# The token mix of three batches between the steps of block 1's last tile

## The chip, the core and the metric

The kernel runs on one core of one Trainium2 chip. The metric is the device time of one execution in microseconds (us). Before the change it is 862.94 us, the median of three runs (862.87 to 863.96); less is better.

## The reference, cut to what matters

```python
x = attention(q, k, v, f_logit)                   # gated linear attention, [4, 768, 384]
x = x + relu(layer_norm(x) @ w_ch1) @ w_ch2       # block 1, hidden width 1536
h = relu(x.transpose(0, 2, 1) @ w_tok1) @ w_tok2  # block 2, token mix: 768 tokens -> 256 -> 768
u = x + h.transpose(0, 2, 1)
return u + relu(u @ m_ch1) @ m_ch2                # block 2, channel mix
```

The token mix of a batch needs all 768 tokens of that batch after block 1, and no other batch. Block 2's channel mix of a token needs that token after the mix.

## The kernel before, in words

All matrices are fp32. Each operand is split into a high part in the fast fp32r format (written by ScalarE) and a low part, the rest (written by VectorE), and a product is three matmuls: high by high, high by low, low by high.

The tokens are worked on in tiles of 384 (half a batch). Block 1 is tiles n = 0 to 7, block 2's channel mix is tiles n = 8 to 15. A tile has NF = 12 steps, counted on over all tiles as t = 12 n + f; step 84 is the first of the last tile of block 1 and step 95 its last. In step t TensorE runs `up` (nine matmuls of 384 columns, `L917` to `L919`) for hidden piece t + 1 (in block 2, t + 2) and `down` (nine, `L932` to `L934`) for piece t. Between them ScalarE writes `hid_hi` (`L465`) and VectorE `hid_lo` (`L669`). `block_input` transposes the next tile's input on TensorE (`L905`), then ScalarE and VectorE write `act_hi` and `act_lo`; in block 1 the layer norm on VectorE (`L650`) goes before it. `residual` adds the accumulators to x (`L683`).

The token mix has 24 token tiles of 128, t = 6 b + c. `split_tile` writes `xs_hi` (ScalarE, `L478`) and `xs_lo` (VectorE, `L688`) of one; `mix_in` is six matmuls for each (`L962` to `L964`, 36 for a batch); the gate makes `g_hi` (`L492`) and `g_lo` (`L701`) of the result; `mix_out` is six matmuls for a token tile (`L977` to `L979`), and VectorE adds each result to x (`L708`). Before the change all four batches of it stand between block 1 and block 2, in the order in 0, in 1, out 0, in 2, out 1, in 3, out 2, out 3.

The weights come in 14 pieces of 768 KB through two stage buffers, each split by ScalarE (`L419`) and VectorE (`L551`). Pieces 6 and 7 are the mix's own, 8 to 10 block 2's `w1` and 11 to 13 its `w2`. The load of piece g waits until VectorE is through with piece g - 2.

The order on each engine is the order in which its function here issues the work. Each engine works its own list in order and waits for the others by semaphores alone. PSUM has eight banks: `ring` is banks 0 to 2 (attention, and the mix), `hid_banks` is 3 and 4 (up and the inputs of block 1), `acc` is 5 to 7. `bank_uses` says which bank a result gets and which earlier user must be read out first (`bank_free`).

Of the kernel before, what the change touches and what calls it, by code (L numbers as in the profile page):

```python
# [5 lines left out]
ALU = mybir.AluOpType  # L6
# [73 lines left out]

def bank_uses():
    at, before, held = {}, {}, {}
    n_banks, count = 2, 0

    def use(name):
        nonlocal count
        i = count % n_banks
        count += 1
        at[name], before[name] = i, held.get(i)
        held[i] = name  # L90

    for k in range(KD):
        use(("in", 0, k))
    use(("up", 0))
    for n in range(HALVES):
        for f in range(NF):
            if (t := n * NF + f + 1) < HALVES * NF:
                use(("up", t))
            if n + 1 < HALVES and 0 <= f - INPUT_AT < KD:
                use(("in", n + 1, f - INPUT_AT))  # L100
    for t in range(TILES):
        use(("out", t))
    for k in range(KD):
        use(("in", HALVES, k))
    n_banks, count = 5, 0
    for n in range(HALVES, 2 * HALVES):
        if n == HALVES:
            use(("up", n * NF))
            use(("up", n * NF + 1))
        for f in range(NF):  # L110
            if (t := n * NF + f + 2) < 2 * HALVES * NF:
                use(("up", t))
            if n + 1 < 2 * HALVES and 0 <= f - INPUT2_AT < KD:
                use(("in", n + 1, f - INPUT2_AT))
    return at, before
# [5 lines left out]
def build_program(nc, q_t, k_t, f_t, v_n, v_t, g_ln, w_ch1, w_ch2, w_tok1, w_tok2, m_ch1, m_ch2,  # L121
# [9 lines left out]
    with base:  # L131
# [47 lines left out]
        hid_banks2 = hid_banks + ring  # L179

# [219 lines left out]
        def _(engine):  # L400
# [79 lines left out]
            def mix_in(r, b):  # L480
                banks = ring if b % 2 == 0 else acc
                for c in range(NC):
                    if b * NC + c + 2 < TILES:
                        split_tile(r, b * NC + c + 2)
                    t = b * NC + c
                    if t % 3 == 2 and t // 3 < 2 * KD:
                        split_weight(r, 2 * KD + 2 + t // 3)
                for k in range(KT):
                    ac.wait_ge(s_mixed[k], n_tile(r, b * NC + NC - 1))
                    if b >= 2:  # L490
                        ac.wait_ge(s_mo, n_tile(r, (b - 2) * NC + NC - 1))
                    engine.activation(g_hi[:, b % 2, k, :], banks[k][:, 0:DIM], ACT.Relu).then_inc(s_g_hi)  # L492

            def body(r):
# [3 lines left out]
                for n in range(HALVES):  # L498
                    for f in range(NF):
                        if (t := n * NF + f + 1) < HALVES * NF:  # L500
                            up(r, t)
                        if r == 0:
                            stages(PLAN.get(n * NF + f, ()))
                        if r == 0 and n == 0 and f in (1, 3):
                            split_weight(0, 4 + f // 2)
                        if n + 1 < HALVES and 0 <= f - INPUT_AT < KD:
                            block_input(r, n + 1, f - INPUT_AT)
                        if n + 1 == HALVES and f in (2, 5):
                            split_weight(r, 2 * KD + f // 3)
                        if n + 1 == HALVES and f in (7, 9):  # L510
                            split_tile(r, f // 9)
                for b in range(B):
                    mix_in(r, b)
                for k in range(KD):
                    block_input(r, HALVES, k)
                up(r, HALVES * NF)
                up(r, HALVES * NF + 1)
                for n in range(HALVES, 2 * HALVES):
                    for f in range(NF):
                        if (t := n * NF + f + 2) < 2 * HALVES * NF:  # L520
                            up(r, t)
                        if n + 1 < 2 * HALVES and 0 <= f - INPUT2_AT < KD:
                            block_input(r, n + 1, f - INPUT2_AT)

# [20 lines left out]
        def _(engine):  # L545
# [145 lines left out]
            def mix_in(r, b):  # L691
                banks = ring if b % 2 == 0 else acc
                for c in range(NC):
                    t = b * NC + c
                    if t + 2 < TILES:
                        split_tile(r, t + 2)
                    if t % 3 == 2 and t // 3 < 2 * KD:
                        split_weight(r, 2 * KD + 2 + t // 3)
                for k in range(KT):
                    ve.wait_ge(s_g_hi, n_g(r, b, k))  # L700
                    engine.scalar_tensor_tensor(g_lo[:, b % 2, k, :], banks[k][:, 0:DIM], 0.0,  # L701
                                                g_hi[:, b % 2, k, :].bitcast(F32), ALU.max, ALU.subtract).then_inc(s_g)

            def mix_out(r, b):
                for c in range(NC):
                    t = b * NC + c
                    ve.wait_ge(s_mo, n_tile(r, t))
                    engine.tensor_tensor(x[:, b, c, :], hid_banks[BANK_AT["out", t]][:, 0:DIM], x[:, b, c, :],  # L708
                                         ALU.add).then_inc(s_xm)

            def body(r):
# [5 lines left out]
                for n in range(HALVES):  # L717
                    for f in range(NF):
# [6 lines left out]
                        if n + 1 == HALVES and f in (2, 5):  # L725
                            split_weight(r, 2 * KD + f // 3)
# [12 lines left out]
                        if n + 1 == HALVES and f in (7, 9):  # L739
                            split_tile(r, f // 9)  # L740
                    residual(r, n)
                mix_in(r, 0)
                for b in range(B):
                    if b + 1 < B:
                        mix_in(r, b + 1)
                    mix_out(r, b)
                for k in range(KD):
                    block_input(r, HALVES, k)
                up(r, HALVES * NF)
                up(r, HALVES * NF + 1)  # L750
                for n in range(HALVES, 2 * HALVES):
                    for f in range(NF):
                        if (t := n * NF + f + 2) < 2 * HALVES * NF:
                            up(r, t)
                        if n + 1 < 2 * HALVES and 0 <= f - INPUT2_AT < KD:
                            block_input(r, n + 1, f - INPUT2_AT)
                    residual(r, n)
# [52 lines left out]
        def _(engine):  # L810
# [67 lines left out]
            def bank_free(r, use):  # L878
                before = BANK_BEFORE[use]
                if before is None:  # L880
                    return
# [4 lines left out]
                if before[0] == "out":  # L886
                    te.wait_ge(s_xm, n_tile(r, before[1]))
# [52 lines left out]
            def acc_free(r, n, j):  # L940
                if n == HALVES:
                    te.wait_ge(s_g, n_g(r, B - 1))
# [3 lines left out]
            def mix_in(r, b):  # L946
                banks = ring if b % 2 == 0 else acc
                for c in range(NC):
                    t = b * NC + c
                    i = t % HC  # L950
                    te.wait_ge(s_xs, n_tile(r, t))
                    te.wait_ge(s_wlo, n_w(r, 2 * KD))
                    for k in range(KT):
                        if c == 0 and b >= 2:
                            te.wait_ge(s_g, n_g(r, b - 2))
                        elif c == 0 and b == 1:
                            te.wait_ge(s_res, n_res(r, HALVES - 1))
                        elif c == 0:
                            te.wait_ge(s_x, ITEMS)
                        cols = slice(k * P, (k + 1) * P)  # L960
                        dst = banks[k][:, 0:DIM]
                        engine.matmul(dst, t1_hi[:, c, cols], xs_hi[:, i, :], start=c == 0, stop=False)  # L962
                        engine.matmul(dst, t1_hi[:, c, cols], xs_lo[:, i, :], start=False, stop=False)
                        engine.matmul(dst, t1_lo[:, c, cols], xs_hi[:, i, :], start=False,  # L964
                                      stop=c == NC - 1).then_inc(s_mixed[k])

            def mix_out(r, b):
# [3 lines left out]
                for c in range(NC):  # L971
                    t = b * NC + c
                    dst = hid_banks[BANK_AT["out", t]][:, 0:DIM]
                    cols = slice(c * P, (c + 1) * P)
                    bank_free(r, ("out", t))
                    for k in range(KT):
                        engine.matmul(dst, t2_hi[:, k, cols], g_hi[:, s, k, :], start=k == 0, stop=False)  # L977
                        engine.matmul(dst, t2_hi[:, k, cols], g_lo[:, s, k, :], start=False, stop=False)
                        m = engine.matmul(dst, t2_lo[:, k, cols], g_hi[:, s, k, :], start=False, stop=k == KT - 1)  # L979
                    m.then_inc(s_mo)  # L980

            def body(r):
# [3 lines left out]
                for n in range(HALVES):  # L986
                    for f in range(NF):
                        if (t := n * NF + f + 1) < HALVES * NF:
                            up(r, t)
                        if r == 0:  # L990
                            stages(PLAN.get(n * NF + f, ()))
                        down(r, n * NF + f)
                        if n + 1 < HALVES and 0 <= f - INPUT_AT < KD:
                            block_input(r, n + 1, f - INPUT_AT)
                mix_in(r, 0)
                for b in range(B):
                    if b + 1 < B:
                        mix_in(r, b + 1)
                    mix_out(r, b)
                for k in range(KD):  # L1000
                    block_input(r, HALVES, k)
# [79 lines left out]
```

## Time and profile before

| | |
|---|---|
| median of three runs | 862.94 us (862.87 to 863.96) |
| the profiled execution | 864.13 us, its span 862.3 us |
| TensorE matmuls | 804.1 us busy, 93% of the span |
| VectorE | 421.9 us, 49% |
| ScalarE | 207.6 us, 24% |
| GpSimd | 40.1 us, 5% |

The profiled execution is one execution of the program, taken by the hardware profiler; the span is the time from its first to its last instruction. TensorE's matmuls are pipelined: one of 384 columns is listed as 0.33 us, and the next starts 0.17 us after it, so time on TensorE is read from the starts of successive matmuls. A value in square brackets at the end of a timeline row is the idle time of that engine before the row and what ended it.

### The profile page before, as it was taken

To read this page: it belongs to the slowest core of one execution; us is meant where nothing else is said; L and a number is where in the kernel's file an instruction comes from. 1 tells how busy PE (TensorE), PEld (TensorE's weight loads), DVE (VectorE), ACT (ScalarE), POOL (GpSimd) and SP (SyncE) were. 2 spreads that over 40 slices of the span, in tenths; PEclk is the share of its full clock that TensorE was granted. 3 is DMA by queue.
4 is the path that set the end of the run, shared out by engine and by line. 5 is a ranking of instruction groups with operands and counts; after the bars stand their busy time and mean duration, and the time that the engine had idled before them with its cause. 6 is when DMAs were issued, how large, how long until landed. Compare 5 with 4: busy or idle time off the path is not lost.

```text
span 862.3 us, 13068 instructions
## 1 busy us (share of the span) xinstructions
PE 804.1 (93%) x5472; PEld 759.8 (88%) x5472; DVE 421.9 (49%) x872; ACT 207.6 (24%) x415; POOL 40.1 (5%) x48
## 2 busy tenths in 40 slices
PE   1759999999999999999999989999999999999996
PEld 1648899898898888989899979899999999999996
DVE  6949775765757657665243575322223222222221
ACT  2313232222222222222222451121212122121210
POOL 1101110100001000000000000000000000000000
PEclk9759999999999999999999999999999999999999
DMA  7441212122121221130001130000000000000000
GB/s 202 152 119 54 73 32 63 32 63 62 32 64 32 63 63 32 42 126 1 1 1 50 56 116 1 1 1 28 1 28 21 7 29 1 29 1 28 0 29 31
DMA packets 34257, 38.01 MB, mean 44 GB/s; under 512 B 15248, under 2 KB 33168, under 8 KB 34192
## 3 DMA queue, kind: packets, MB, share of 16 engines
q1 hardware_dynamic: 34192, 37.11, 14.2%
q8 instruction: 45, 0.74, 0.4%
q14 instruction: 20, 0.16, 0.1%
HBM read 32.38 MB, written 4.72 MB: 43 GB/s over the span
## 4 chain that ended last, share of the span: by engine, by line
PE 86%; DVE 5%; issue 3%; DMA 2%; ACT 2%; SPq 1%; POOL 0%; DVEq 0%; POOLq 0%
PE bank L932 13%; PE bank L917 12%; PE bank L919 12%; PE bank L918 12%; PE bank L934 11%; PE bank L933 11%; PE bank L858 2%; PE bank L865 2%; PE bank L837 2%; PE bank L905 2%; PE bank L874 1%; DVE w_lo L551 1%; PE bank L848 1%; DMA fs<-in_f_t 1%; DVE inv L567 1%
## 5 line engine op out<-in xcount | busy, mean ns | idle before, releaser
L669 DVE SCALAR_TENSOR_TENSOR hid_lo<-bank,hid_hi 128x384 fp32r<-128x384 f32 x192 | 106.7, 556 | 329.3 <-ACT hid_hi L465 329.2
L465 ACT ACTIVATE hid_hi<-bank 128x384 fp32r<-128x384 f32 x192 | 94.3, 491 | 446.1 <-PE bank L919 446.1
L932 PE MATMUL bank<-w_hi,hid_hi 128*128 128x384 f32 x576 | 200.2, 348 | 0.0
L917 PE MATMUL bank<-act_hi,w_hi 128*128 128x384 f32 x576 | 197.6, 343 | 2.5 <-DVE act_lo L661 1.4
L919 PE MATMUL bank<-act_hi,w_lo 128*128 128x384 f32 x576 | 194.0, 337 | 0.0
L918 PE MATMUL bank<-act_lo,w_hi 128*128 128x384 f32 x576 | 193.4, 336 | 0.0
L934 PE MATMUL bank<-w_hi,hid_lo 128*128 128x384 f32 x576 | 192.8, 335 | 0.0
L933 PE MATMUL bank<-w_lo,hid_hi 128*128 128x384 f32 x576 | 192.7, 335 | 0.0
L932 PEld LDWEIGHTS bank<-w_hi,hid_hi 128*128 128x128 f32 x576 | 108.1, 188 | 6.4 <-issue 3.1
L917 PEld LDWEIGHTS bank<-act_hi,w_hi 128*128 128x128 f32 x576 | 109.0, 189 | 3.1 <-DVE act_lo L661 1.7
L918 PEld LDWEIGHTS bank<-act_lo,w_hi 128*128 128x128 f32 x576 | 109.2, 190 | 0.0
L919 PEld LDWEIGHTS bank<-act_hi,w_lo 128*128 128x128 f32 x576 | 108.8, 189 | 0.0
L933 PEld LDWEIGHTS bank<-w_lo,hid_hi 128*128 128x128 f32 x576 | 108.3, 188 | 0.0
L934 PEld LDWEIGHTS bank<-w_hi,hid_lo 128*128 128x128 f32 x576 | 108.1, 188 | 0.0
L567 DVE RECIPROCAL inv<-fs 112x128 f32<-112x128 f32 x96 | 85.6, 920 | 0.0
L361 POOL TENSOR_TENSOR qs<-qs,fs 112x384 f32<-112x384 f32 x32 | 32.3, 1010 | 263.1 <-DVE fs L559 246.9
L837 PE MATMUL bank<-qs,ks 48*128 48x128 f32 x384 | 32.7, 306 | 12.1 <-DVE sums L590 11.8
L837 PEld LDWEIGHTS bank<-qs,ks 48*128 48x128 f32 x384 | 26.2, 202 | 17.8 <-issue 14.2
L559 DVE TENSOR_TENSOR_SCAN fs<-fs,least 112x128 f32<-112x128 f32 x96 | 34.2, 411 | 8.0 <-ACT fs L406 8.0
L610 DVE TENSOR_TENSOR scores<-bank,mask 128x384 f32<-128x384 f32 x64 | 32.5, 550 | 0.5
L858 PE MATMUL bank<-scores,vs 128*64 128x128 f32 (+1 forms) x384 | 30.5, 298 | 0.0
L858 PEld LDWEIGHTS bank<-scores,vs 128*64 128x64 f32 (+1 forms) x384 | 22.1, 139 | 7.6 <-issue 7.2
(65 smaller groups left out, 632.1 us busy)
## 6 DMA issues: line engine op xcount, KB each, us to landing
fs<-in_f_t SPq DMA_DIRECT2D x32, 168.0 KB, 2.5
ks<-in_k_t SPq DMA_DIRECT2D x32, 168.0 KB, 2.6
qs<-in_q_t SPq DMA_DIRECT2D x32, 168.0 KB, 2.9
vs<-in_v_n SPq DMA_DIRECT2D x32, 144.0 KB, 3.2
stage<-in_w_ch SPq DMA_DIRECT2D x6, 768.0 KB, 4.9
stage<-in_m_ch SPq DMA_DIRECT2D x6, 768.0 KB, 4.4
out<-o_sb SPq DMA_DIRECT2D x24, 192.0 KB, 2.0
stage<-in_w_tok SPq DMA_DIRECT2D x2, 768.0 KB, 7.4
```

The costliest lines, as they stand in the source:

```text
L465: engine.activation(hid_hi[:, t % HID, :], src[:, 0:HT], ACT.Relu).then_inc(s_hid_hi)
L559: engine.tensor_tensor_scan(piece, piece, least[0:ROWS, :], 1.0, ALU.mult, ALU.max).then_inc(s_decay)
L567: engine.reciprocal(inv[:, m % 2, cols], fs[:, m % LR, cols]).then_inc(s_inv)
L669: engine.scalar_tensor_tensor(hid_lo[:, t % HID, :], src, 0.0, hid_hi[:, t % HID, :].bitcast(F32), ALU.max, ALU.subtract).then_inc(s_hid)
L837: t = engine.matmul(ring[1 + j][:, cols], ks[lo:hi, i, cols], qs[lo:hi, i, cols], start=True, stop=True)
L858: engine.matmul(ring[0][lo:lo + vhi - vlo, c * CH:(c + 1) * CH], vs[:, i, c, vlo:vhi], scores[:, (2 * m + j) % AR, c, :], start=c == 0, st ...
L917: engine.matmul(pb[:, 0:HT], w1_hi[:, k, cols], hi, start=k == 0, stop=False)
L918: engine.matmul(pb[:, 0:HT], w1_hi[:, k, cols], lo, start=False, stop=False)
L919: m = engine.matmul(pb[:, 0:HT], w1_lo[:, k, cols], hi, start=False, stop=k == KD - 1)
L932: engine.matmul(dst, hid_hi[:, i, cols], w2_hi[:, f, :], start=f == 0, stop=False)
L933: engine.matmul(dst, hid_hi[:, i, cols], w2_lo[:, f, :], start=False, stop=False)
L934: m = engine.matmul(dst, hid_lo[:, i, cols], w2_hi[:, f, :], start=False, stop=f == NF - 1)
```

## The change

The mix is no longer one block of work. `mix_plan` hands out its parts to steps: the splits of the first two token tiles to steps 82 and 83, in, gate and out of batches 0 and 1 and in and gate of batch 2 to steps 84 to 95 (out of batch 1 runs among in of batch 2), between a step's `up` and its `down` on TensorE. What is left (in of batch 3, out of batches 2 and 3) follows as `MIX_AFTER`, with the three transposes of block 2's first input ahead of out of batch 3. Weight piece 6 moves from step 86 to step 78, piece 7 from step 89 to 85, pieces 12 and 13 into steps 97 and 99 of block 2; 8 to 11 stay behind block 1. All of in now uses banks 0 and 1 (before, every second batch used `acc`), so in of a batch waits for the gate of the one before it. The twelve outs among the steps use bank 2 alone; the outs behind them go round banks 3, 4, 5, 6, 7 (before, 3 and 4).

```diff
+def mix_plan():
+    last = (HALVES - 1) * NF
+    plan = {last - 6: [("weight", 2 * KD)], last - 2: [("split", 0)], last - 1: [("split", 1)],
+            last + NF + 1: [("weight", 3 * KD + 3)], last + NF + 3: [("weight", 3 * KD + 4)]}
+
+    def into(b, c):
+        t = b * NC + c
+        return ([("split", t + 2)] if t + 2 < TILES else []) + [("in", b, c)]
+
+    tokens = [sum((into(0, c) for c in range(NC)), []) + [("gate", 0)]]
+    for b in (1, 2):
+        tokens.append(sum(([("out", b - 1, c)] + into(b, c) for c in range(NC)), []) + [("gate", b)])
+    for part, (begin, end) in zip(tokens, ((0, 3), (3, 7), (7, 12))):
+        for f in range(begin, end):
+            n = end - begin
+            plan[last + f] = part[len(part) * (f - begin) // n:len(part) * (f - begin + 1) // n]
+    plan[last + 1].append(("weight", 2 * KD + 1))
+    b, g = B - 1, 2 * KD + 2
+    after = into(b, 0) + [("weight", g)] + into(b, 1) + [("out", b - 1, 0)] + into(b, 2) + [("out", b - 1, 1)]
+    after += into(b, 3) + [("weight", g + 1)] + into(b, 4) + [("out", b - 1, 2)] + into(b, 5) + [("gate", b)]
+    after += [("weight", g + 2)] + [("out", b - 1, c) for c in range(3, NC)]
+    after += [("input", k) for k in range(KD)]
+    after += [("out", b, c) for c in range(NC)]
+    after.insert(len(after) - 2, ("weight", g + KD))
+    return plan, after
...
+            for what in MIX.get(n * NF + f, ()):
+                if what[0] == "out":
+                    use(what, 4)
+    all_five = itertools.cycle((0, 1, 5, 6, 7))
+    for what in MIX_AFTER:
+        if what[0] == "out":
+            use(what, next(all_five))
+        if what[0] == "input":
+            use(("in", HALVES, what[1]), 2 + what[1])
...
         hid_banks2 = hid_banks + ring
+        mix_banks = hid_banks2 + acc
...
+            def mix(r, at):
+                for what in at:
+                    if what[0] == "in":
+                        mix_in(r, *what[1:])
+                    if what[0] == "out":
+                        mix_out(r, *what[1:])
+                    if what[0] == "input":
+                        block_input(r, HALVES, what[1])
...
                         if r == 0:
                             stages(PLAN.get(n * NF + f, ()))
+                        mix(r, MIX.get(n * NF + f, ()))
                         down(r, n * NF + f)
```

ScalarE and VectorE have a `mix` of the same shape, with the splits and gates; it stands behind the step's `up` (`hid_hi`, `hid_lo`) and, on VectorE, ahead of the statistics, the layer norm and the residual.

VectorE before, step 78 of block 1 (`hid_lo` of hidden piece 79, then the last tile's layer norm; the number behind bank is the PSUM bank):

```order
L641 TENSOR_SCALAR rstd<-stat 128x3 [waits s_aggr]
L669 SCALAR_TENSOR_TENSOR hid_lo<-bank3,hid_hi 128x384 [waits s_hid_hi]
L650 TENSOR_SCALAR norm<-x,stat,rstd 128x384 [waits s_in,s_rstd]
L650 TENSOR_SCALAR norm<-x,stat,rstd 128x384 x2
L669 SCALAR_TENSOR_TENSOR hid_lo<-bank4,hid_hi 128x384 [waits s_hid_hi]
L661 SCALAR_TENSOR_TENSOR act_lo<-bank3,g_sb,act_hi 128x384 [waits s_act_hi]
```

VectorE with the change, the same place:

```order
L674 TENSOR_SCALAR rstd<-stat 128x3 [waits s_aggr]
L702 SCALAR_TENSOR_TENSOR hid_lo<-bank3,hid_hi 128x384 [waits s_hid_hi]
L584 TENSOR_TENSOR t1_lo<-stage,t1_hi 128x1536 [waits s_whi]
L683 TENSOR_SCALAR norm<-x,stat,rstd 128x384 [waits s_in,s_rstd]
L683 TENSOR_SCALAR norm<-x,stat,rstd 128x384 x2
L702 SCALAR_TENSOR_TENSOR hid_lo<-bank4,hid_hi 128x384 [waits s_hid_hi]
L694 SCALAR_TENSOR_TENSOR act_lo<-bank3,g_sb,act_hi 128x384 [waits s_act_hi]
```

The low part of weight piece 6 (`t1_lo`) stands between `hid_lo` of hidden piece 79 and the layer norm, which stands ahead of `hid_lo` of piece 80.

VectorE before, the end of the mix and the start of block 2 (`x<-bank` is the add of one out):

```order
L708 TENSOR_TENSOR x<-bank3,x 128x384 [waits s_mo]
L708 TENSOR_TENSOR x<-bank4,x 128x384 [waits s_mo]
L708 TENSOR_TENSOR x<-bank3,x 128x384 [waits s_mo]
L708 TENSOR_TENSOR x<-bank4,x 128x384 [waits s_mo]
L664 TENSOR_TENSOR act_lo<-bank3,act_hi 128x384 [waits s_act_hi]
L664 TENSOR_TENSOR act_lo<-bank4,act_hi 128x384 [waits s_act_hi]
L664 TENSOR_TENSOR act_lo<-bank3,act_hi 128x384 [waits s_act_hi]
L669 SCALAR_TENSOR_TENSOR hid_lo<-bank3,hid_hi 128x384 [waits s_hid_hi]
L669 SCALAR_TENSOR_TENSOR hid_lo<-bank4,hid_hi 128x384 [waits s_hid_hi]
```

VectorE with the change, the same place:

```order
L739 TENSOR_TENSOR x<-bank3,x 128x384 [waits s_mo]
L697 TENSOR_TENSOR act_lo<-bank0,act_hi 128x384 [waits s_act_hi]
L697 TENSOR_TENSOR act_lo<-bank1,act_hi 128x384 [waits s_act_hi]
L697 TENSOR_TENSOR act_lo<-bank2,act_hi 128x384 [waits s_act_hi]
L739 TENSOR_TENSOR x<-bank4,x 128x384 [waits s_mo]
L739 TENSOR_TENSOR x<-bank5,x 128x384 [waits s_mo]
L739 TENSOR_TENSOR x<-bank6,x 128x384 [waits s_mo]
L739 TENSOR_TENSOR x<-bank7,x 128x384 [waits s_mo]
L584 TENSOR_TENSOR w2_lo<-stage,w2_hi 128x1536 [waits s_whi]
L739 TENSOR_TENSOR x<-bank3,x 128x384 [waits s_mo]
L739 TENSOR_TENSOR x<-bank4,x 128x384 [waits s_mo]
L702 SCALAR_TENSOR_TENSOR hid_lo<-bank3,hid_hi 128x384 [waits s_hid_hi]
```

The input's `act_lo` moved ahead of batch 3's six adds, and the low part of piece 11 (`w2_lo`) stands ahead of the last two of them, whose banks 3 and 4 are those of block 2's first two `up`.

## Rows read from the trace of the kernel before

**Rows 1.** The page: busy time of an engine (share of the span); the chain that ended last.

```profile
PE 804.1 (93%) x5472; PEld 759.8 (88%) x5472; DVE 421.9 (49%) x872; ACT 207.6 (24%) x415; POOL 40.1 (5%) x48
PE 86%; DVE 5%; issue 3%; DMA 2%; ACT 2%; SPq 1%; POOL 0%; DVEq 0%; POOLq 0%
```

**Rows 2.** Busy time by stretch: length, PE, PEld, DVE, ACT, POOL, granted clock, DMA share, GB/s.

```profile
460.00:480.00 20.00, 20.00 (x117) 20.00 (x116) 7.30 (x9) 5.50 (x9) 0.00 (x0) 1.00 0.23 79
487.00:547.20 60.20, 53.11 (x298) 50.44 (x296) 40.49 (x65) 23.68 (x38) 0.00 (x0) 1.00 0.17 53
547.20:854.40 307.20, 307.19 (x1791) 306.15 (x1791) 75.95 (x140) 57.59 (x117) 0.00 (x0) 1.00 0.04 14
```

**Rows 3.** PE's waits, 430 to 560 us: us in total, times, longest.

```profile
PE bank L962 <- DVE xs_lo L688: 3.1, 4, 1.1
PE bank L977 <- DVE x L708: 2.2, 2, 1.6
PE bank L917 <- DVE act_lo L664: 1.2, 1, 1.2
```

**Rows 4.** Lines 962 and 977: count, duration in ns, first and last start.

```profile
L962 PE MATMUL bank<-xs_hi,t_hi x48: 334/334/444, 486.8 to 530.8; 128*128 128x384 f32 x48
L977 PE MATMUL bank<-g_hi,t_hi x48: 334/334/445, 502.1 to 543.3; 128*128 128x384 f32 x48
```

**Rows 5.** Timeline of PE, five places: start, us, line, operation, idle before.

```profile
437.39 0.49 PE L905 MATMUL bank<-ident,norm 128*128 128x128 f32 x3
437.64 0.42 PE L917 MATMUL bank<-act_hi,w_hi 128*128 128x384 f32 x1
...
449.34 0.33 PE L932 MATMUL bank<-w_hi,hid_hi 128*128 128x384 f32 x1
...
450.90 0.33 PE L917 MATMUL bank<-act_hi,w_hi 128*128 128x384 f32 x1
...
486.78 0.34 PE L962 MATMUL bank<-xs_hi,t_hi 128*128 128x384 f32 x1
...
520.77 0.44 PE L977 MATMUL bank<-g_hi,t_hi 128*128 128x384 f32 x1 [0.63 <-DVE x L708]
...
547.17 0.44 PE L917 MATMUL bank<-act_hi,w_hi 128*128 128x384 f32 x1 [1.17 <-DVE act_lo L664]
```

**Rows 6.** Timeline of DVE, the same columns.

```profile
433.43 0.56 DVE L669 SCALAR_TENSOR_TENSOR hid_lo<-bank,hid_hi 128x384 fp32r<-128x384 f32 x1 [0.92 <-ACT hid_hi L465]
433.91 1.25 DVE L650 TENSOR_SCALAR norm<-x,stat,rstd 128x384 f32<-128x384 f32 x3
...
450.06 0.56 DVE L669 SCALAR_TENSOR_TENSOR hid_lo<-bank,hid_hi 128x384 fp32r<-128x384 f32 x1 [2.56 <-ACT hid_hi L465]
...
459.42 0.56 DVE L669 SCALAR_TENSOR_TENSOR hid_lo<-bank,hid_hi 128x384 fp32r<-128x384 f32 x1 [2.56 <-ACT hid_hi L465]
460.80 1.76 DVE L551 TENSOR_TENSOR t_lo<-stage,t_hi 128x1536 fp32r<-128x1536 f32 x1 [0.82 <-ACT t_hi L419]
...
504.40 1.01 DVE L701 SCALAR_TENSOR_TENSOR g_lo<-bank,g_hi 128x384 fp32r<-128x384 f32 x2
505.33 1.01 DVE L708 TENSOR_TENSOR x<-bank,x 128x384 f32<-128x384 f32 x2
...
514.44 1.76 DVE L551 TENSOR_TENSOR w_lo<-stage,w_hi 128x1536 fp32r<-128x1536 f32 x1 [0.82 <-ACT w_hi L419]
516.12 1.49 DVE L688 TENSOR_TENSOR xs_lo<-x,xs_hi 128x384 fp32r<-128x384 f32 x3
...
546.56 0.56 DVE L664 TENSOR_TENSOR act_lo<-bank,act_hi 128x384 fp32r<-128x384 f32 x1 [0.29 <-ACT act_hi L456]
```

**Rows 7.** Timeline of ACT, the same columns.

```profile
449.53 0.49 ACT L465 ACTIVATE hid_hi<-bank 128x384 fp32r<-128x384 f32 x1 [2.63 <-PE bank L919]
...
512.94 1.47 ACT L419 ACTIVATE w_hi<-stage 128x1536 fp32r<-128x1536 f32 x1
```

**Rows 8.** The stage buffers: loads of weight pieces, from issue to landing.

```profile
DMA to landing us min/median/max: 4.2/4.7/9.8
```

More of the change, by code:

```diff
@@ L1 @@
+import itertools
 from contextlib import ExitStack
@@ L507, in body @@
                             block_input(r, n + 1, f - INPUT_AT)
[L508 to L515, printed above, removed]
+                        mix(r, MIX.get(n * NF + f, ()))
+                mix(r, MIX_AFTER)
                 up(r, HALVES * NF)
@@ L689, in split_tile, with mix @@
                                      ALU.subtract).then_inc(s_xs)
[L691 to L709, printed above, removed]
+            def mix(r, at):
+                for what in at:
+                    if what[0] == "weight":
+                        split_weight(r, what[1])
+                    if what[0] == "split":
+                        split_tile(r, what[1])
+                    if what[0] == "gate":
+                        b = what[1]
+                        for k in range(KT):
+                            ve.wait_ge(s_g_hi, n_g(r, b, k))
+                            engine.scalar_tensor_tensor(g_lo[:, b % 2, k, :], ring[k][:, 0:DIM], 0.0,
+                                                        g_hi[:, b % 2, k, :].bitcast(F32), ALU.max, ALU.subtract).then_inc(s_g)
+                    if what[0] == "out":
+                        b, c = what[1:]
+                        ve.wait_ge(s_mo, n_tile(r, b * NC + c))
+                        engine.tensor_tensor(x[:, b, c, :], mix_banks[BANK_AT[what]][:, 0:DIM], x[:, b, c, :],
+                                             ALU.add).then_inc(s_xm)
+                    if what[0] == "input":
+                        block_input(r, HALVES, what[1])
             def body(r):
@@ L738, in body @@
                                                  ALU.is_gt).then_inc(s_flag)
-                        if n + 1 == HALVES and f in (7, 9):
-                            split_tile(r, f // 9)
                     residual(r, n)
[L742 to L748, printed above, removed]
+                mix(r, MIX_AFTER)
                 up(r, HALVES * NF)
@@ L941, in acc_free @@
                 if n == HALVES:
-                    te.wait_ge(s_g, n_g(r, B - 1))
+                    te.wait_ge(s_xm, n_tile(r, TILES - 1))
                 elif n:
                     te.wait_ge(s_res, n_res(r, n - 1, j))
[L946 to L965, printed above, removed]
@@ L967, in mix_out, with mix, mix_in @@
-            def mix_out(r, b):
+            def mix(r, at):
+                for what in at:
+                    if what[0] == "in":
+                        mix_in(r, *what[1:])
+                    if what[0] == "out":
+                        mix_out(r, *what[1:])
+                    if what[0] == "input":
+                        block_input(r, HALVES, what[1])
+            def mix_in(r, b, c):
+                t = b * NC + c
+                i = t % HC
+                te.wait_ge(s_xs, n_tile(r, t))
+                te.wait_ge(s_wlo, n_w(r, 2 * KD))
+                if r == 0:
+                    te.wait_ge(s_x, ITEMS)
+                if b:
+                    te.wait_ge(s_g, n_g(r, b - 1))
+                for k in range(KT):
+                    cols = slice(k * P, (k + 1) * P)
+                    dst = ring[k][:, 0:DIM]
+                    engine.matmul(dst, t1_hi[:, c, cols], xs_hi[:, i, :], start=c == 0, stop=False)
+                    engine.matmul(dst, t1_hi[:, c, cols], xs_lo[:, i, :], start=False, stop=False)
+                    engine.matmul(dst, t1_lo[:, c, cols], xs_hi[:, i, :], start=False,
+                                  stop=c == NC - 1).then_inc(s_mixed[k])
@@ L970, in mix_out @@
                 te.wait_ge(s_wlo, n_w(r, 2 * KD + 1))
[L971 to L980, printed above, removed]
+                dst = mix_banks[BANK_AT["out", b, c]][:, 0:DIM]
+                cols = slice(c * P, (c + 1) * P)
+                if BANK_AT["out", b, c] >= 5:
+                    te.wait_ge(s_res, n_res(r, HALVES - 1))
+                bank_free(r, ("out", b, c))
+                for k in range(KT):
+                    engine.matmul(dst, t2_hi[:, k, cols], g_hi[:, s, k, :], start=k == 0, stop=False)
+                    engine.matmul(dst, t2_hi[:, k, cols], g_lo[:, s, k, :], start=False, stop=False)
+                    m = engine.matmul(dst, t2_lo[:, k, cols], g_hi[:, s, k, :], start=False, stop=k == KT - 1)
+                m.then_inc(s_mo)
             def body(r):
@@ L994, in body @@
                             block_input(r, n + 1, f - INPUT_AT)
[L995 to L1001, printed above, removed]
+                mix(r, MIX_AFTER)
                 up(r, HALVES * NF)
```

65 lines of the change are left out of this document (31 added, 34 removed).

## The prediction

> **What bounds the kernel now.** I read the busy times and the chain first: TensorE's matmuls take 93% of the span and TensorE is 86% of the chain that ended last [rows 1]. So a change gains only where TensorE waits, and the busy time by stretch says where. In block 1's last tile (460 to 480) and through block 2 (547.2 to 854.4) TensorE has no idle time; between them, in the token mix, it is busy 53.1 of 60.2 us while VectorE has 40.5 us of work [rows 2]. TensorE's waits there are for VectorE's lists: `xs_lo`, the adds of the outs, and `act_lo` of block 2's first input [rows 3]. The granted clock is 1.00 (2.4 GHz) in all three stretches [rows 2], so no clock is to be won back.
>
> How much waits, from starts: nine matmuls of 384 columns take 450.90 - 449.34 = 1.56 us, 0.1733 us each [rows 5]. The mix starts at 486.78 and block 2's first `up` at 547.17: 60.39 us. In it stand 48 x 3 matmuls of in and 48 x 3 of out [rows 4], 288 x 0.1733 = 49.9 us, and nine transposes; three take 437.64 - 437.39 = 0.25 us [rows 5], nine 0.75. So 60.39 - 50.7 = 9.7 us of the mix are waits and the slow starts behind them. This is all that the change can gain.
>
> **What moves into the last tile.** In for three batches and out for two are 5 x 36 = 180 matmuls. Nothing is removed: they cost 180 x 0.1733 = 31.2 us if no wait comes with them. I went through the twelve steps with these delays: a group's end on TensorE to ScalarE's start, 449.53 - 449.34 = 0.19; ScalarE's start to VectorE's, 450.06 - 449.53 = 0.53; VectorE's row 0.56; its end to TensorE, 547.17 - (546.56 + 0.56) = 0.05 [rows 5 to 7]. A first matmul after a wait is listed 0.44 instead of 0.33, so each wait costs 0.11 beyond itself [rows 5]. A step is now `up` 1.56, two or three groups of 1.04, `down` 1.56: 5.2 to 6.2 us instead of 3.12. `xs_lo` of a token tile is asked for at least two groups of in after it could be written. `g_lo` of a batch is ready 0.19 + 0.53 + 0.56 = 1.3 us after its last in, and `down` covers 1.56 of it. An out waits for bank 2: the add of the out before it needs 0.19 + 0.56 + 0.05 = 0.80 us, and between two outs stands at least one in (1.04). The work of VectorE per step is one `hid_lo`, two or three splits or adds and sometimes a gate, 0.47 each back to back (two `g_lo` from 504.40 to the next start at 505.33 [rows 6]), under 3 us of at least 5.2. Piece 7's split (1.76) falls in step 85, whose next use of VectorE by TensorE is 3 us later. Cost of waits: 0. The bounds: never below 0, and above, if VectorE is one operation late at the three places where only one in stands between two outs, 3 x (0.80 + 0.47 - 1.04 + 0.11) = 1.0 us.
>
> By the Trainium skill's Perfetto Trace Analysis, Optimizing Tensor Performance, independent matmul groups should rotate through different PSUM banks so that reading one out overlaps the next group; the change does the opposite for twelve outs. By that rule there would be a stall at each out (the third rival below); by the rows an in of 1.04 stands against 0.80.
>
> **What moves ahead of the tile.** Piece 6's split goes to step 78, between `hid_lo` of hidden piece 79 and the layer norm. `t_lo` starts 460.80 - 459.42 = 1.38 us after the `hid_lo` ahead of it, since ScalarE's part must come first [rows 6]. Here: 433.43 + 1.38 = 434.81, its successor 1.68 later (516.12 - 514.44) at 436.49, the norm's three operations (1.25 with their overlap) to 437.69, then `hid_lo` of piece 80 to 438.25. Before, the norm started at 433.91 [rows 6]. TensorE wants that `hid_lo` at 437.64, where `up` of piece 81 takes the bank that it reads [rows 5]. So `up` starts at 438.30, 0.65 us late. Nothing behind it can be made good, since TensorE is full from there on: cost 0.65. Bounds: 0.2 (if the norm's operations lie closer and the transposes hide part) and 1.7 (the whole of `t_lo`).
>
> **What is left between the blocks.** From the end of block 1's last `down`, as 0, TensorE has 3 x 36 = 108 matmuls and nine transposes: 18.7 + 0.75 = 19.5 us without waits. VectorE's list decides the rest. It comes from gate 2 at about -0.4 and does three residuals (0.47 each) to 1.0, `xs_lo` 20 to 1.5, piece 8 (1.68) to 3.2, then splits and adds as they come; `xs_lo` 21 is there at 3.7, wanted at 5.2; 22 at 4.7, wanted at 6.2; piece 9 from 6.3 to 8.0; `xs_lo` 23 at 6.3, wanted at 8.3. In of batch 3 ends at 9.36. ScalarE then does two gates, and piece 10 from 10.0 to 11.5 (1.47 [rows 7]). From here VectorE is the chain: piece 10 from 11.50 to 13.18, three adds, three `act_lo`, three adds at 0.47 to 17.4; the fourth add waits for its out, which ends at 17.39 on TensorE: 17.6 to 18.07; piece 11 to 19.75; the fifth add ends at 20.31. That add reads bank 3, which block 2's first `up` takes. TensorE is done at 19.5 and starts at 20.36: 0.9 us of wait. Piece 10's load can go out at 3.3 and lands 4.7 us later (median [rows 8]), 2 us ahead of its use; piece 11's at 8.1, 1 us ahead. Bounds of this part: 19.5, if no wait comes, and 22.0: nine of these operations at their full 0.56 add 0.8, and a load that lands after 9.8 us [rows 8] holds piece 10 up by 3.1 us, of which I take half as the bound's share, since later waits absorb some.
>
> Block 2's own 307.2 us have no idle time [rows 2] and keep their matmuls. Pieces 12 and 13 now fall in steps 97 and 99. There a step gives VectorE 3.12 us for a `hid_lo` and 1.76, the same as piece 6 had among the steps of 460 to 480, where TensorE did not wait [rows 2, 6]; `hid_lo` has five banks and more than a step of lead. Cost 0, and if that cover failed, at most 0.5 us each.
>
> **The sum.** Before 60.39. After 31.2 + 0.65 + 20.35 = 52.2. Gain 8.2 us. The profiled execution is 864.13 us (span 862.3 and 1.8 around it), so 855.9; it stands 1.19 above the median of 862.94, which gives 854.7. I put 0.1 on it for the thin margins: **854.8 us**, its own range 853.9 to 856.2.
>
> The rows give 0.1733 us for a matmul. The Trainium skill's TensorE: Matmul & The Clock Gate, Back-to-back issue gap, gives N/2.4 + 2.5 ns, 0.1625 for 384 columns; an estimate by it would make the 180 matmuls 29.3 us and the gain 2 us more. The measured pitch decides.
>
> **The rivals.**
> 1. All waits go: VectorE is fast enough at both ends and the norm's place costs nothing. Gain 9.7, 853.2 us. For it: the two waits forecast are each under 1 us. Against: both follow from a fixed order and measured durations. Chance 0.12.
> 2. The same mechanism with later operations: step 78 costs 1.2, the tile's thin places 1.0, the end 21.6. Gain 60.39 - 31.2 - 1.2 - 1.0 - 21.6 = 5.4, 857.5 us. For it: the places where 0.24 us is all that is left. Chance 0.20.
> 3. The single bank of the twelve outs stalls TensorE, the other side: if VectorE's in-order list (behind `hid_lo`, the splits, the gates) or bank 2 exposes the whole read-out each time, 12 x (0.80 + 0.11) = 10.9 us against 8.2 of gain: 2.7 slower, 865.6 us. It decides from 8.2 / 12 = 0.68 us a stall. Against it: an in or a `down` stands between all outs. Chance 0.04.
> 4. The change does not do what it says: the waits move into the steps, where `hid_lo` comes late, about as much as they were, 0.6 to 0.8 us a step: no change, 863. Against: before, a step leaves VectorE 12.7 of 20 us free [rows 2]. Chance 0.03.
>
> The forecast keeps 0.61. Less than 0.2% (1.7 us) is about what a measurement of this kernel can tell from no change. Faster by more: the forecast, 1 and 2, 0.93; within: 0.03; slower: 0.04. The range goes from 853.2 (rival 1) to 858.5 (rival 2, and the upper bounds above together: 1.05 + 1.0 + 1.65 = 3.7 on 854.8). It leaves out rivals 3 and 4 and the tails of 1 and 2, under 0.2.
>
> **What would show it.** TensorE without waits from step 84 to 95, these 12 steps 67.1 us long (before 35.9). One wait of some 0.5 to 0.7 us ahead of `up` in step 80 (hidden piece 81), for `hid_lo` of piece 80. Behind block 1 20.4 us to block 2's first `up`, which waits 0.8 to 0.9 us for an add (the fifth of batch 3). Wrong would be: waits of out's first matmuls for adds among the steps (rival 3), of `down` for `hid_lo` (rival 4), a gap for a `w_lo` whose load was late, or a block 2 longer than 307.2 us.

## The result

The changed kernel takes 853.95 us (median of four, 853.33 to 854.22) against 862.9 (861.82 to 863.96) for the kernel before on the same chip: ratio 0.9893, 95% interval 0.9879 to 0.9907. On a second chip it was 855.05 (six runs, 854.39 to 856.78) against 862.61: 0.9911 (0.9896 to 0.9926). Predicted were 854.8 us and a range of 853.2 to 858.5. The kernel is 1.0% faster.

The page of the changed kernel, the rows that answer to [rows 1] and, under them, the busy time by stretch (last tile, rest of the mix, block 2; columns as in [rows 2]):

```profile
PE 802.1 (94%) x5472; PEld 759.6 (89%) x5472; DVE 419.8 (49%) x872; ACT 207.6 (24%) x415; POOL 40.0 (5%) x48
PE 89%; DVE 4%; issue 3%; DMA 1%; ACT 1%; SPq 1%; POOL 0%; DVEq 0%; POOLq 0%
```

```profile
448.62:515.86 67.24, 67.24 (x389) 67.24 (x389) 28.36 (x55) 19.04 (x38) 0.38 (x1) 1.00 0.04 13
515.86:536.48 20.62, 19.92 (x118) 19.57 (x117) 17.65 (x28) 8.85 (x12) 0.00 (x0) 1.00 0.35 115
536.48:843.20 306.72, 306.72 (x1791) 305.82 (x1791) 79.74 (x143) 60.33 (x119) 0.00 (x0) 1.00 0.05 17
```

TensorE's matmuls are 94% of a shorter span and 89% of the chain. In the last tile (steps 84 to 95, 67.24 us for the 67.1 forecast) it is busy all the time, and VectorE has 28.4 us of work there; in what is left between the blocks it idles 0.70 us. That is its only named wait from 430 to 560 us, where [rows 3] had three large ones (us in total, times, longest):

```profile
PE bank L944 <- DVE x L739: 0.7, 1, 0.7
```

TensorE's timeline at the four places that the prediction counts from (columns as in [rows 5]; lines 932, 944, 961 and 994 are the transposes, `up`, `down` and in of this kernel):

```profile
434.44 0.73 PE L932 MATMUL bank<-ident,norm 128*128 128x128 f32 x3
435.31 0.45 PE L944 MATMUL bank<-act_hi,w_hi 128*128 128x384 f32 x1
...
515.68 0.34 PE L961 MATMUL bank<-w_hi,hid_lo 128*128 128x384 f32 x1
515.86 0.34 PE L994 MATMUL bank<-xs_hi,t_hi 128*128 128x384 f32 x1
...
536.48 0.45 PE L944 MATMUL bank<-act_hi,w_hi 128*128 128x384 f32 x1 [0.70 <-DVE x L739]
...
843.00 0.34 PE L961 MATMUL bank<-w_hi,hid_lo 128*128 128x384 f32 x1
```

`up` of step 80 starts 435.31 - 434.44 = 0.87 us after the transposes began, 0.62 later than in [rows 5] (0.25). The first in behind block 1 starts at 515.86 and block 2's first `up` at 536.48: 20.62 us. VectorE's rows at both places (columns as in [rows 6]):

```profile
431.85 1.76 DVE L584 TENSOR_TENSOR t_lo<-stage,t_hi 128x1536 fp32r<-128x1536 f32 x1 [0.82 <-ACT t_hi L455]
433.53 1.26 DVE L683 TENSOR_SCALAR norm<-x,stat,rstd 128x384 f32<-128x384 f32 x3
434.70 0.55 DVE L702 SCALAR_TENSOR_TENSOR hid_lo<-bank,hid_hi 128x384 fp32r<-128x384 f32 x1
...
533.74 0.56 DVE L739 TENSOR_TENSOR x<-bank,x 128x384 f32<-128x384 f32 x1 [0.45 <-PE bank L1011]
534.21 1.75 DVE L584 TENSOR_TENSOR w_lo<-stage,w_hi 128x1536 fp32r<-128x1536 f32 x1
535.88 1.01 DVE L739 TENSOR_TENSOR x<-bank,x 128x384 f32<-128x384 f32 x2
```

At 431.85 is the split of piece 6 ahead of the norm, at 434.70 `hid_lo` of piece 80. It ends at 435.25, and `up` starts 0.06 us later. The list of waits does not name this delay, since the three transposes cover most of it: they wait for the late norm and are drawn out to 0.73 us (0.49 in [rows 5]). Further, at 533.74 is the fourth add of batch 3, at 534.21 piece 11, and at 535.88 the last two adds, the first of which TensorE waited for.

Distances inside one execution are measured much better than its total. In every profile below I read the same four: A from the last tile's first transposes to the next `up`, B from there to the end of block 1's last `down`, C from there to block 2's first `up`, D from there to the start of the last matmul.

| kernel, profile | A | B | C | D | median, us | ratio to before (95%) |
|---|---|---|---|---|---|---|
| before, first | 0.25 | 49.14 | 60.39 | 306.88 | 862.9 | |
| before, second | 0.25 | 49.14 | 60.40 | 308.45 | 863.47 (one run) | |
| before, third | 0.25 | 49.14 | 60.37 | 308.08 | 864.65 (one run) | |
| changed, first | 0.87 | 80.55 | 20.62 | 306.52 | 853.95 | 0.9893 (0.9879 to 0.9907) |
| changed, second | 0.87 | 80.52 | 20.62 | 306.89 | 855.05 | 0.9911 (0.9896 to 0.9926) |
| `norm_first` | 0.25 | 80.50 | 20.58 | 306.86 | 851.64 | 0.9876 (0.9854 to 0.9897) |
| `w11_last` | 0.86 | 80.53 | 19.76 | 306.76 | 852.34 | 0.9880 (0.9862 to 0.9898) |
| `both` | 0.25 | 80.56 | 19.77 | 306.76 | 851.28 | 0.9871 (0.9852 to 0.9889) |
| `no_steps` | 0.87 | 49.18 | 52.45 | 306.40 | 854.71 | 0.9899 (0.9862 to 0.9935) |
| `pairs` | 0.87 | 85.20 | 20.62 | 306.54 | 858.68 | 0.9949 (0.9932 to 0.9966) |
| `weights_back` | 0.87 | 80.54 | 28.53 | 308.56 | 864.31 | 1.0013 (0.9998 to 1.0028) |
| `inputs_last` | 0.87 | 80.54 | 21.51 | 306.49 | 855.05 | 0.9914 (0.9898 to 0.9931) |
| `before_w` | 0.25 | 49.14 | 58.02 | 307.98 | 860.41 | 0.9976 (0.9964 to 0.9988) |
| `before_in` | 0.24 | 49.14 | 60.50 | 306.50 | 861.6 | 0.9993 (0.9982 to 1.0003) |

In the profiles of one kernel, A, B and C repeat within 0.03 us from chip to chip. Their sum falls by 109.78 - 102.04 = 7.74 us with the change.

### The profile page after: what moved, and what is told of

It is laid out like the page before. It is cut to its first block, busy times and chain, and to the rows that moved or that the text cites. A ratio compares the mean times of both kernels' runs of the same rounds, so it can differ in the third digit from the quotient of the medians.

```text
span 852.0 us, 13066 instructions
## 1 busy us (share of the span) xinstructions
PE 802.1 (94%) x5472; PEld 759.6 (89%) x5472; DVE 419.8 (49%) x872; ACT 207.6 (24%) x415; POOL 40.0 (5%) x48
## 4 chain that ended last, share of the span: by engine, by line
PE 89%; DVE 4%; issue 3%; DMA 1%; ACT 1%; SPq 1%; POOL 0%; DVEq 0%; POOLq 0%
PE bank L959 13%; PE bank L944 12%; PE bank L946 12%; PE bank L945 12%; PE bank L961 12%; PE bank L960 11%; PE bank L883 3%; PE bank L890 2%; PE bank L862 2%; PE bank L932 2%; PE bank L899 1%; PE bank L873 1%; DVE inv L600 1%; PE bank L996 1%; PE bank L994 1%
## 5 line engine op out<-in xcount | busy, mean ns | idle before, releaser
L890 PE MATMUL bank<-qs,state 48*48 48x128 f32 x320 | 25.8, 291 | 2.9 <-DVE state L631 2.9
```

The lines of the kernel that those rows point to most:

```text
L890: t = engine.matmul(ring[0][lo:hi, c * CH:(c + 1) * CH], state[lo:hi, p, g - 1, :], qs[lo:hi, i, c * CH:(c + 1) * CH], start=False, stop=c ...
```

## The experiments

**Is the gain what the distances say?** The changed kernel once more, unedited (`after2`).

> The changed kernel again, unedited. Theory A (the gain is what the mix and the step ahead of it give, and the rest of the measured gain is scatter of the kernel's start): in this run the distances inside the program are those of its first profile (20.6 us from the end of block 1's last down to block 2's first up, 80.5 us from the first up behind the last tile's first transposes to that end), while the time of the first transposes of the last tile moves by up to 3 us; time 853.3 to 855. Rival S (the changed program starts faster by itself): the last tile's first transposes stand again at about 434.4 us and not near the 437.4 us of the kernel before.

A, B and C came out within 0.03 us. The last tile's first transposes stood at 437.53 us in place of 434.44, as late as in the kernel before (437.39, 436.70 and 436.50 in its three profiles). Theory A holds and rival S falls: the 2.95 us by which the first pair of profiles differed ahead of the tile were scatter of the start. VectorE's first weight split shows most of it, of the first and of the second profile of the changed kernel:

```profile
20.88 1.75 DVE L584 TENSOR_TENSOR w_lo<-stage,w_hi 128x1536 fp32r<-128x1536 f32 x1
```

```profile
23.38 1.75 DVE L584 TENSOR_TENSOR w_lo<-stage,w_hi 128x1536 fp32r<-128x1536 f32 x1
```

The second is 2.50 us behind the first before any token of the mix exists. Both programs are the same, so this is one execution against another. ScalarE's waits for the loads of `fs` in the first 65 us (total, times, longest), first and second profile:

```profile
ACT fs L442 <- DMA fs<-in_f_t: 15.4, 6, 5.9
```

```profile
ACT fs L442 <- DMA fs<-in_f_t: 17.0, 5, 8.3
```

The longest is 2.4 us longer in the second, which is nearly all of the 2.50. The end scatters too: from the start of the last matmul to the end of the span it is 9.0 us in the first profile of the changed kernel, 7.0 in the second, and 6.6 to 9.1 in all fourteen profiles.

**The two remaining waits, one at a time.** Piece 6 to step 82 (`norm_first`):

```diff
-    plan = {last - 6: [("weight", 2 * KD)], last - 2: [("split", 0)],
+    plan = {last - 2: [("weight", 2 * KD), ("split", 0)],
```

> Weight piece 6 is split in step 82 instead of 78, behind the layer norm. Theory A: the wait of 0.6 us ahead of up in step 80 goes and nothing else changes, 0.6 us less than the changed kernel, about 853.3. Rival: the work only shifts, piece 6 now holds up VectorE ahead of the mix's first in at step 84, and the time stays at 853.95.

A is back at 0.25 us and B unchanged. The timeline around the transposes:

```profile
436.82 0.49 PE L932 MATMUL bank<-ident,norm 128*128 128x128 f32 x3
437.07 0.42 PE L944 MATMUL bank<-act_hi,w_hi 128*128 128x384 f32 x1
```

So the place of piece 6 costs the change 0.62 us and nothing else wants it there. The total scatters by 5 us (850.93 to 855.90), far more than the 0.6 asked about; the verdict rests on the distance.

Piece 11 behind the last add (`w11_last`):

```diff
-    after.insert(len(after) - 2, ("weight", g + KD))
+    after.append(("weight", g + KD))
```

> VectorE's low part of weight piece 11 stands behind the last two adds of batch 3 instead of ahead of them. Theory A: the wait of block 2's first up for an add (0.70 us, and 0.11 of slow start) goes, 0.8 us less, about 853.1. Rival: hid_lo of block 2's first pieces now stands behind piece 11 and down waits for it instead, the time stays at 853.95.

C falls from 20.62 to 19.76, by 0.86 for 0.8 expected, and no named wait of TensorE is left from 432 to 560 us; the 0.62 ahead of step 80 (A is 0.86) are still there. `down` does not wait for `hid_lo`.

**Both edits together** (`both`):

> Both edits together (piece 6 in step 82, piece 11's low part behind the last add). Theory A: the two gains add, 1.4 us less than the changed kernel, about 852.5, and TensorE has no wait from the last attention stage to the end of block 2. Rival: one of the two waits comes back in another place and under 1 us is gained.

With both edits the sum of A, B and C is 100.58 against 102.01 (the same chip's changed kernel): 1.43 us, and TensorE runs from the last out into block 2 without a gap (line 1011 is out, line 944 `up`):

```profile
535.34 0.34 PE L1011 MATMUL bank<-g_hi,t_lo 128*128 128x384 f32 x1
535.52 0.34 PE L944 MATMUL bank<-act_hi,w_hi 128*128 128x384 f32 x1
```

The median is 851.28 against 855.05 on that chip. Of these 3.8 us the distances account for 1.43; in the two profiles another 2.59 us lie ahead of the last tile (transposes at 434.94 against 437.53), where both programs are the same. This is the version with the shortest distances, and its median is 1.3% under the kernel before.

**Does it take the steps of the tile?** `no_steps` leaves the order and the banks of the change but puts all four batches behind block 1:

```diff
-    for part, (begin, end) in zip(tokens, ((0, 3), (3, 7), (7, 12))):
...
+    plan[last + 1] = [("weight", 2 * KD + 1)]
...
+    after = sum((into(0, c) for c in range(NC)), []) + [("gate", 0)]
+    for b in range(1, B):
+        after += into(b, 0) + into(b, 1) + [("out", b - 1, 0)] + into(b, 2) + [("out", b - 1, 1)]
+        after += into(b, 3) + into(b, 4) + [("out", b - 1, 2)] + into(b, 5) + [("gate", b), ("weight", weights[b])]
+        after += [("out", b - 1, c) for c in range(3, NC)]
```

> No part of the mix runs among the steps of the last tile: all four batches follow behind block 1 in the changed kernel's manner (three outs of the batch before held back behind each gate's in, banks in turn, block 2's first input ahead of batch 3's outs, pieces 6, 7, 12 and 13 where the change puts them). Theory A (what counts is that each of TensorE's waits has other matmuls beside it and that fewer weight splits stand in VectorE's list): TensorE needs 50.7 us for the mix, waits 1.4 us at the first gate, 0.9 at the end and about 1 in between: 54 us against the 52.0 of the change, time about 856. Rival T (the slack of VectorE among the steps is what gives the gain): the mix stays near its 60 us, time 860 to 863.

B + C is 101.63 us against 101.17 of the changed kernel: as built, running among the steps is worth 0.5 us. Rival T falls. Theory A is right on the wait at the first gate (its row; total, times, longest):

```profile
PE bank L989 <- DVE g_lo L729: 1.3, 1, 1.3
```

The 0.9 that I had put at the end do not come, and the 1 in between neither. At the end it is the banks. TensorE's first `up` of block 2 and VectorE's rows there (line 579 is piece 11, line 734 the adds):

```profile
539.40 0.34 PE L939 MATMUL bank<-act_hi,w_hi 128*128 128x384 f32 x1
```

```profile
537.51 0.56 DVE L734 TENSOR_TENSOR x<-bank,x 128x384 f32<-128x384 f32 x1 [0.45 <-PE bank L1006]
537.99 1.75 DVE L579 TENSOR_TENSOR w_lo<-stage,w_hi 128x1536 fp32r<-128x1536 f32 x1
539.65 1.02 DVE L734 TENSOR_TENSOR x<-bank,x 128x384 f32<-128x384 f32 x2
```

Piece 11 stands between the fourth add and the last two just as in the changed kernel, and `up` starts before it is through. With 24 outs in place of 12 going round the five banks, the last two land on banks 5 and 6, and block 2's first `up` takes bank 3. So the comparison gives `no_steps` an advantage of 0.86 us that has nothing to do with the steps. Against `w11_last`, which has no wait at that end either (B + C = 100.29), the steps are worth 1.3 us, about the wait at the first gate. Another bank for the fifth out should take the changed kernel's last wait away too; that was not run.

**The part of the weights.** Pieces 12 and 13 back behind block 1 (`weights_back`):

```diff
-            last + NF + 1: [("weight", 3 * KD + 3)], last + NF + 3: [("weight", 3 * KD + 4)]}
+            }
...
-    after.insert(len(after) - 2, ("weight", g + KD))
+    after[-2:-2] = [("weight", g + KD), ("weight", g + KD + 1), ("weight", g + KD + 2)]
```

> Pieces 12 and 13 are split behind block 1 again, behind piece 11 and ahead of the last two adds; the mix stays among the steps. Theory A: piece 12 adds 1.7 us to VectorE's list, and piece 13's load can only start when piece 11 is through at 19.7 us, lands 4.7 later, and is split by both engines by 27.8: block 2's first up waits 8 us more than in the changed kernel, about 862. Rival: the load is hidden and only the splits count, 3.4 us more, about 857.3.

C is 28.53, 7.91 more, as worked out: the load chain through two stage buffers, not the 3.4 us of splits. Pieces 11 and 12 are split back to back, and then both engines wait for the load of piece 13 (ScalarE's part, VectorE's rows):

```profile
543.95 1.48 ACT L455 ACTIVATE w_hi<-stage 128x1536 fp32r<-128x1536 f32 x1 [5.46 <-DMA stage<-in_m_ch]
```

```profile
537.57 3.42 DVE L584 TENSOR_TENSOR w_lo<-stage,w_hi 128x1536 fp32r<-128x1536 f32 x2
545.46 1.76 DVE L584 TENSOR_TENSOR w_lo<-stage,w_hi 128x1536 fp32r<-128x1536 f32 x1 [4.47 <-ACT w_hi L455]
```

D is 1.7 to 2.0 longer too than in the changed kernel's profiles: TensorE's granted clock is 0.50 (1.2 GHz) for the first 4.3 us of block 2 behind the 8.6 us wait (its waits, then the window, columns as in [rows 2]):

```profile
PE bank L944 <- DVE x L739: 8.6, 1, 8.6
```

```profile
547.70:552.00 4.30, 4.26 (x13) 4.26 (x14) 0.90 (x2) 0.49 (x1) 0.00 (x0) 0.50 0.00 0
```

The other direction, the kernel before with that one part of the change:

```diff
-                    if t % 3 == 2 and t // 3 < 2 * KD:
+                    if t % 3 == 2 and t // 3 < 4:
...
+                        if n == HALVES and f in (1, 3):
+                            split_weight(r, 3 * KD + 3 + f // 2)
```

> The kernel before with one part of the change alone: pieces 12 and 13 are split in steps 97 and 99 of block 2. Theory A: of the waits in the mix before, the two behind these splits go (1.30 + 0.11 at 516.72 us and 0.80 + 0.11 at 520.77): 2.3 us, the mix 58.1 us instead of 60.4. Rival W (the two splits are the whole of VectorE's lag, since all later work stands behind them): the waits at the end go too and the mix is under 56.

C is 58.02, 2.37 less: just the two waits behind these splits. One of four waits for `xs_lo` and one of two for an add are gone from [rows 3]:

```profile
PE bank L966 <- DVE xs_lo L690: 2.0, 3, 1.1
PE bank L981 <- DVE x L710: 1.5, 1, 1.5
```

Rival W falls.

**The input ahead of the outs**, in the kernel before (`block_input` moved ahead of `mix_out` of batch 3, also in `bank_uses`):

> The kernel before with one other part alone: block 2's first input stands ahead of batch 3's outs, on banks 3 and 4 in turn with them. Theory A: the 2.7 us of waits at the end go, but with two banks the input's transposes and the first outs behind them wait for act_lo instead, about 2.3 us; the mix 60.0 us, time within 0.5 us of the kernel before. Rival: the outs hide the input's read-out in full, the mix 57.7 us.

C is 60.50, no gain: with two banks the wait only moves to other rows, here to the first out of batch 3 and to block 2's first `up`:

```profile
PE bank L919 <- DVE x L709: 0.7, 1, 0.7
PE bank L979 <- DVE act_lo L665: 0.4, 1, 0.4
```

And in the changed kernel, the same part undone:

> As the changed kernel, but block 2's first input stands behind batch 3's outs again (its ScalarE and VectorE parts too). Theory A: the last transposes wait for nothing, but act_lo of the third comes only behind the last adds in VectorE's list; from the end of block 1's last down to block 2's first up 22.3 us instead of 20.6, about 1.7 us more. Rival: piece 11 no longer stands between the adds and the input, so the add's wait goes and the sum stays within 0.3 us of the changed kernel.

C is 21.51, 0.89 more. That is neither figure. VectorE's rows:

```profile
535.73 0.56 DVE L739 TENSOR_TENSOR x<-bank,x 128x384 f32<-128x384 f32 x1 [0.48 <-PE bank L1011]
536.21 1.75 DVE L584 TENSOR_TENSOR w_lo<-stage,w_hi 128x1536 fp32r<-128x1536 f32 x1
537.87 1.01 DVE L739 TENSOR_TENSOR x<-bank,x 128x384 f32<-128x384 f32 x2
538.81 1.48 DVE L697 TENSOR_TENSOR act_lo<-bank,act_hi 128x384 fp32r<-128x384 f32 x3
```

Piece 11 starts 17.34 us behind block 1's end (518.87) and not 18.35 as in the changed kernel (534.21 - 515.86), so about half of the expected cost was made good. In both kernels VectorE has to wait for the fourth out ahead of piece 11 (0.48 and 0.45 us). What came sooner is that out: TensorE no longer runs the nine transposes, 0.90 us, ahead of batch 3's outs. I had left the fourth out where it was.

**One bank for twelve outs** (`pairs`), the outs two by two:

```diff
-        tokens.append(sum(([("out", b - 1, c)] + into(b, c) for c in range(NC)), []) + [("gate", b)])
+        tokens.append(sum(([("out", b - 1, c), ("out", b - 1, c + 1)] + into(b, c) + into(b, c + 1) for c in range(0, NC, 2)), [])
+                      + [("gate", b)])
```

> Among the steps the outs of bank 2 come in pairs, then two ins; five pairs have nothing between their two outs. Theory A: the second out of each such pair waits for the add of the first, 0.80 us and 0.11 of slow start: 5 x 0.91 = 4.6 us more than the changed kernel, about 858.5. Rival: the waits are longer, since the add stands behind a split or a hid_lo in VectorE's list, 5 x 1.4 = 7 us or more; or they are hidden by matmuls that can be taken ahead, no change.

B is 85.20, 4.65 more, with these waits for the add on bank 2:

```profile
PE bank L1010 <- DVE x L740: 3.3, 5, 0.7
```

Five of them, 0.93 each with the slow start. The Trainium skill's rule (Perfetto Trace Analysis, Optimizing Tensor Performance) is that independent groups should rotate through the banks. Two outs in a row on one bank bear it out, at 0.93 us each; with one group of in (1.04 us) between the outs the changed kernel has none of these waits.

**The clock at the start of block 2.** D was 306.88 in the first profile of the kernel before, 308.45 in the second.

> The kernel before a third time, unedited, for its clock at the start of block 2. In its second profile the granted clock was 0.66 over the first 5 us of block 2 and block 2 took 308.45 us to its last matmul; in the first profile 1.00 and 306.88. Theory C (the cluster of three waits ahead of block 2's first up brings the clock down in some executions and not in others): either of the two pairs shows again, 308.0 to 308.6 with a lowered clock or 306.4 to 306.9 with 1.00. Rival: the length of block 2 varies without the clock (neither pair).

308.08 with a clock of 0.66: the second pair. The window of the first 5 us of block 2, second and third profile of the kernel before:

```profile
546.40:551.40 5.00, 4.91 (x19) 4.91 (x20) 0.59 (x2) 0.49 (x1) 0.00 (x0) 0.66 0.00 0
```

```profile
546.50:551.50 5.00, 5.00 (x21) 5.00 (x21) 0.56 (x1) 0.73 (x2) 0.00 (x0) 0.66 0.00 0
```

The rows ahead of it in `before_w`, which shows the same (columns as in [rows 5]; 909 is the transposes, 921 and 922 `up`):

```profile
540.55 0.55 PE L909 MATMUL bank<-ident,x 128*128 128x128 f32 x3 [0.33 <-DVE x L710]
541.40 0.55 PE L909 MATMUL bank<-ident,x 128*128 128x128 f32 x3 [0.30 <-DVE act_lo L666]
543.12 0.69 PE L921 MATMUL bank<-act_hi,w_hi 128*128 128x384 f32 x1 [1.18 <-DVE act_lo L666]
543.61 0.52 PE L922 MATMUL bank<-act_lo,w_hi 128*128 128x384 f32 x1
543.93 0.52 PE L923 MATMUL bank<-act_hi,w_lo 128*128 128x384 f32 x1
```

The matmul behind the third wait is followed after 0.49 us and the next after 0.32, where 0.17 is the full pace. TensorE had idled three times within 2.9 us, 1.18 at the longest. Of the four profiles with this end of the mix (before three times, `before_w`) three have the lower clock there, at 1.1 to 1.6 us each; of the other ten only `weights_back` has, behind its 8.6 us. `before_in`, which shares all but the end with the kernel before, has 306.50. It has three waits in a row as well (0.32, 0.30 and 0.41), 7 us ahead of block 2, and kept 1.00 behind them. `inputs_last` has a single wait of 1.62 us ahead of block 2 and 306.49. That the cluster of waits brings the clock down fits these fourteen profiles; it was not produced at will, and why one execution escapes it stays open.

## Why the prediction was right, and where it was off

- The waits of 9.7 us in the mix, and that TensorE alone bounds what surrounds it: confirmed. The change and `both` take them away one after the other, down to B + C = 100.33; less the tile's own 49.14 that is 51.2 us, against the 50.7 worked out without any wait.
- 180 matmuls among the steps for 31.2 us without a wait: 80.55 - 49.14 = 31.41, and no wait in the rows. The 0.2 over are 0.1745 us a matmul instead of 0.1733.
- Piece 6 ahead of the norm, 0.65: measured 0.62, and shown by taking it away.
- What is left between the blocks, 20.35: measured 20.62. The wait for the fifth add was forecast at 0.9 and is 0.86 (0.70 in the rows is the idle time without the last matmul's tail). The 0.27 come from TensorE ahead of the fourth out, for whose add VectorE's chain waits: the nine transposes took 0.90 us (528.37 to 529.27) for the 0.75 I had from threes, and the first out behind them started slowly (its second matmul 0.26 us later for 0.17).
- Block 2 unchanged: 306.5 to 306.9, and pieces 12 and 13 in its steps cost nothing. Here is what the prediction missed with its "no clock is to be won back": it took the first profile's 306.88 as the kernel's before, and two of three executions have 1.2 to 1.6 us more there. Neither profile of the change has.
- The sum: 7.74 us in the distances for 8.2 forecast, and about 1 us on average from the clock. The medians give 9.0 on one chip and 7.6 on the other; they scatter by 1 to 5 us, so the 0.85 between forecast and result is not to be told from scatter. The distances alone gained 0.5 less than forecast; that the first median came out below the forecast all the same is owed to what lies outside them, the clock at the start of block 2 and scatter, and is luck.
- Rival 1 was not reached by the change; `both` has none of the waits left and gains 109.78 - 100.58 = 9.2 us in the distances; rival 2's thin places held, with 0.24 us of margin as worked out; rival 3 needs outs without an in between, at the price worked out; rival 4 did not come.
- What I had not asked is whether the steps matter. `no_steps` has A + B + C = 102.50, so 7.3 of the 7.7 us come without a single step of the tile. Of this the place of pieces 12 and 13 alone gives 2.4 in the kernel before, and the input's place alone nothing. The rest comes from the outs held back behind each gate, the five banks, the places of pieces 8 to 10 and the input together; no run separates these.

## What to carry to other kernels

When one engine is full on both sides of a stretch with waits, first reorder inside the stretch: hold back a few groups of the bounding engine to stand behind each gate, take slow splits that are needed later out of the other engines' in-order lists, and use all free banks. Which of these does most was not separated here. Moving the work in among a neighbour's steps gave only 0.5 of 7.7 us as built and 1.3 like for like, and the split moved out of its way to the wrong place cost 0.6. When results go round several banks, see which of them the next stage takes first, and keep the last, late results off it: `no_steps` was spared the 0.86 us at the end in this way, though nobody had planned it. A stage buffer chain is worth more than its splits (7.9 us against 3.4): look at when a load can start, not at how long the split takes.

## What the runs showed of the hardware that was not expected

- Three short waits in 2.9 us (0.33, 0.30 and 1.18) were followed in three of four profiles by about 3 us at the lower level (1.2 GHz; 0.66 on average over 5 us). The Trainium skill's TensorE: Matmul & The Clock Gate, Loop structure matters more than you think, says that the loop nest decides whether matmuls stay at the full clock, and that VectorE's copies out of PSUM do not break it. The profiles of the changed kernel and its variants agree: the eight without the 8.6 us wait show 1.00 over the first 5 us of block 2.
- The start of this kernel varies by 3 us from one execution to another (the last tile's transposes at 434.4 to 437.8; in the two executions compared 2.5 of 3.1 us of it arose before the first weight split), and its end by 2.5 us, while 100 us of its middle repeat within 0.1 us. Below 0.3% a distance in the profile settles what a median of five runs does not.
